# Block attention and a mixture of experts on one core: the order of attention's work on GpSimd, PE, ScalarE and VectorE is changed

## The chip, the core and the metric

One Trainium2 chip, one core. TensorE (PE) multiplies, ScalarE (ACT) computes exponentials and casts, VectorE (DVE) reduces and adds, GpSimd (POOL) splits operands, SyncE (SP) issues the loads and stores. The metric is device microseconds of one execution; a profiled execution has in addition a span, from its first to its last instruction.

## What is computed

Causal attention by blocks of 64 over 4 batches x 8 heads, sequence 576, head size 64, and then four experts (512 to 1024 to 512) on the 2304 tokens, all in float32:

```python
scores = scale * np.matmul(q, k.transpose(0, 1, 3, 2))
mask = block_i >= block_j                      # blocks of 64 positions
scores = np.where(mask, scores, -1000000000.0)
attn = np.exp(scores - np.max(scores, axis=-1, keepdims=True))
attn = attn / (np.sum(attn, axis=-1, keepdims=True) + 1e-09)
attn_out = np.matmul(attn, v)                  # -> x [2304, 512]
p = domain_probs / (domain_probs.sum(-1, keepdims=True) + 1e-09)
for e in range(4):
    h = np.maximum(x @ w1[e], 0.0)
    out += p[:, e:e + 1] * (h @ w2[e])
```

## The kernel before

Every float32 operand of a matmul is split in two parts of the type fp32r, a high part (a cast) and a low part (the difference), and a product is three matmuls (low-high, high-low, high-high), or two where one operand holds both parts side by side.

Attention takes two heads at a time, a pair: 16 pairs, numbered t. The 576 rows of a pair are five chunks c: four of 128 rows, and a fifth with the 64 tail rows of both heads. For a pair the steps are:

- GpSimd, `split_qk` (L306): scales q (L313), casts k and q (L315, L318), subtracts k_lo and q_lo (L321, L322). `split_v` (L325): casts and low parts of v (L331, L337).
- PE, `scores` (L659): the products of a chunk, into two banks of PSUM; a bank pair is free again when ScalarE has done the exponentials of the chunk two before.
- VectorE, `row_max` (L506), then ScalarE, `exp` (L408): probabilities and their sums.
- PE, `transpose_probs` (L683): the probabilities are turned by a matmul with the identity, in eight fills (`FILLS`, L196) that use two banks by turns; ScalarE, `transposed_hi` (L421), and VectorE, `transposed_lo` (L524), split each fill and free its bank.
- PE, `attend` (L695): the probabilities times v, in parts n = 0 (rows below 256, both heads, bank 6), 1 (the other rows of head 0, bank 7) and 2 (the other rows of head 1, bank 6). ScalarE's `move_output` (L426) moves one half across partitions, VectorE's `add_output` (L530) adds the two halves.
- VectorE, `inverse` (L516): the inverse sums; GpSimd, `spread_inverse` (L341): widens them; PE, `fill_inverse` (L715): turns them into banks 7 and 6, from where VectorE's `scale_output` (L540) multiplies the output.
- ScalarE, `x_hi_of` (L433), and GpSimd, `x_lo_of` (L350): the split of the finished output for the experts.

These are pipelined. Each engine runs its own list `turn(t, ...)`, once for each t, with pairs t, t-1 and t-2 in it: PE computes scores of pair t among the transposes and products of pair t-1; the inverse sums of pair t-2 are filled at the turn's beginning. Operands have two buffers, r = t % 2. The order within an engine is the order of the calls in its `turn`, by hand; engines wait for each other by counting semaphores, and a waiting instruction holds all that is behind it on its engine. GpSimd's turn is short:

```python
def turn(t, r, m, older=True, before=True, after=True):   # GpSimd, L379
    if older:
        x_lo_of(t - 2, r)
    if before:
        spread_inverse(t - 1, 1 - r)
    if after:
        split_qk(t + 1, 1 - r, m + r)
    split_v(t, r, m)
```

`split_qk(p)` waits for its loads and for the scores of pair p-2 (it overwrites their operands); `split_v(p)` for its load and the last product of pair p-2; `x_lo_of(p)` for `x_hi_of(p)` on ScalarE, which waits for `scale_output(p)`; `spread_inverse(p)` for `inverse(p)` and for the fill of pair p-1. SP's queue loads q and k of pair p after the split of pair p-2 and then v after its split of v, in that order.

After attention the weights of the first expert are split by GpSimd (`split_weights`, L357; the first four groups may start when the scores are done), and the experts run in 24 units of 384 rows: eight groups of up-products (L728) and down-products (L817), with ScalarE's and VectorE's split of the hidden values between. The first group's up-products (`first_up`, L733) are spread over PE's last turn of attention.

Of the kernel before, what the change touches and what calls it, by code (L numbers as in the profile page):

```python
# [19 lines left out]
def block_attention_moe(nc, q_d, k_d, v_d, gates_d, w_d, out_d):  # L20
# [3 lines left out]
    PAIRS, _, S = k_d.shape  # L24
# [27 lines left out]
    with ctx:  # L52
# [156 lines left out]
        def parts_of(c):  # L209
            return (0, 1) if c < FULL else (0,)  # L210
# [84 lines left out]
        def _(pool):  # L295
# [82 lines left out]

            def turn(t, r, m, older=True, before=True, after=True):  # L379

                if older:
                    x_lo_of(t - 2, r)
                if before:
                    spread_inverse(t - 1, 1 - r)
                if after:
                    split_qk(t + 1, 1 - r, m + r)
                split_v(t, r, m)

            turn(0, 0, 0, older=False, before=False)
            turn(1, 1, 0, older=False)  # L390
            with pool.Fori(1, PAIRS // 2 - 1) as i:
# [14 lines left out]
        @block.scalar  # L406
        def _(act):
            def exp(p, r, c, parts=None):  # L408
                act.wait_ge(max_ready, CHUNKS * p + c + 1)
                for h in parts or parts_of(c):  # L410
                    for f in FILLS_OF[c]:
                        if h in FILLS[f][1]:
                            wait(act, t_filled[f % 2], fills(p - 1, f))
                    src = scores_of(c, r, h)
                    dst = probs[c][:, h, 0:(c + 1) * P if c < FULL else S]
                    if c == FULL:
                        dst = dst.rearrange("p (a b) -> p a b", a=2)
                    nc.scalar.activation(dst, src, ACT.Exp, bias=neg_max[:, c, h:h + 1],  # L418
                                         accum_out=prob_sum[:, r, c, h:h + 1]).then_inc(exp_done, 1)

            def transposed_hi(p, f):  # L421
                act.wait_ge(t_filled[f % 2], fills(p, f))
                src, dst = t_probs(f, pT_hi)
                nc.scalar.copy(dst, src).then_inc(t_hi[f % 2], 1)  # L424

            def move_output(n, p):  # L426
                act.wait_ge(x_done[n], p + 1)
                for h in heads_of_part[n]:
                    at, size, words = place_of(n, h)
                    nc.scalar.copy(x_moved[h * D:(h + 1) * D, at:at + size],  # L430
                                   banks[(1 - h) * D:(2 - h) * D, X_BANK[n], words:words + size]).then_inc(x_lo_moved[n], 1)

            def x_hi_of(p, r):  # L433
                act.wait_ge(x_scaled, p + 1)
                nc.scalar.copy(x_hi[:, bass.ds(x_offset(p), S)], x_sum[:, r, :]).then_inc(x_hi_out, 1)  # L435

            act.wait_ge(qk_loaded[0], 32)
            nc.scalar.mul(q_hi[0][:, :], q_raw[0][:, :], SCALE).then_inc(first_hi, 1)
            nc.scalar.copy(k_hi[0][:, :], k_raw[0][:, :]).then_inc(first_hi, 1)

            def hidden_hi(n, g, first):
                step = GROUPS * n + g
                act.wait_ge(up_done, step + 1)
                if not (first and g < 2):
                    act.wait_ge(down_done, TILES * (step - 1))
                bank = FIRST_UP_BANK if first and g == 0 else UP_BANK[g % 2]
                nc.scalar.activation(h_hi[g % 2], banks[:, bank, 0:UNIT], ACT.Relu).then_inc(h_hi_ready, 1)  # L447

            def turn(t, r, older=True, before=True, now=True):
                if before:  # L450
                    transposed_hi(t - 1, 4)
                    move_output(0, t - 1)
                if now:
                    exp(t, r, 0)
                if before:
                    transposed_hi(t - 1, 5)
                if now:
                    exp(t, r, 1, (0,))
                if before:
                    transposed_hi(t - 1, 6)  # L460
                if now:
                    exp(t, r, 1, (1,))
                if before:
                    transposed_hi(t - 1, 7)
                if not now:
                    hidden_hi(0, 0, True)
                if older:
                    x_hi_of(t - 2, r)
                if now:
                    exp(t, r, 2)  # L470
                    transposed_hi(t, 0)
                    exp(t, r, 3, (0,))
                    transposed_hi(t, 1)
                if before:
                    move_output(1, t - 1)
                if now:
                    exp(t, r, 3, (1,))
                if before:
                    move_output(2, t - 1)
                if now:  # L480
                    transposed_hi(t, 2)
                    transposed_hi(t, 3)
                    exp(t, r, 4)

            act.wait_ge(zeroed, 2)
            turn(0, 0, older=False, before=False)
            turn(1, 1, older=False)
            with act.Fori(1, PAIRS // 2 - 1) as i:
                turn(2 * i, 0)
                turn(2 * i + 1, 1)  # L490
            turn(PAIRS - 2, 0)
            turn(PAIRS - 1, 1)
            turn(PAIRS, 0, now=False)
            x_hi_of(PAIRS - 1, 1)

            def unit(n, first=False):
                for g in range(1 if first else 0, GROUPS):
                    hidden_hi(n, g, first)

            unit(0, first=True)  # L500
            with act.Fori(1, E * UNITS) as n:
                unit(n)

        @block.vector
        def _(dve):
# [65 lines left out]
                                               h_hi[g % 2].bitcast(F32), ALU.max,  # L571
                                               ALU.subtract).then_inc(h_lo_ready, 1)

            def turn(t, r, before=True, now=True):
                if now:
                    row_max(t, r, 0)
                if before:
                    inverse(t - 1, 1 - r)
                    transposed_lo(t - 1, 4)
                if now:  # L580
                    row_max(t, r, 1)
                if before:
                    add_output(0, t - 1, 1 - r)
                    transposed_lo(t - 1, 5)
                    transposed_lo(t - 1, 6)
                if now:
                    row_max(t, r, 2)
                if before:
                    transposed_lo(t - 1, 7)
                if not now:  # L590
                    hidden_lo(0, 0, FIRST_UP_BANK)
                if now:
                    row_max(t, r, 3)
                    transposed_lo(t, 0)
                    row_max(t, r, 4)
                    transposed_lo(t, 1)
                if before:
                    add_output(1, t - 1, 1 - r)
                    add_output(2, t - 1, 1 - r)
                if now:  # L600
                    transposed_lo(t, 2)
                    transposed_lo(t, 3)
                if before:
                    scale_output(t - 1, 1 - r)

            turn(0, 0, before=False)
            turn(1, 1)
            with dve.Fori(1, PAIRS // 2 - 1) as i:
                turn(2 * i, 0)
                turn(2 * i + 1, 1)  # L610
            turn(PAIRS - 2, 0)
            turn(PAIRS - 1, 1)
            turn(PAIRS, 0, now=False)

            def add_tiles(n, u, e):
                for t in range(TILES):
# [42 lines left out]
        def _(pe):  # L659
# [83 lines left out]
            def turn(t, r, older=True, before=True, now=True):  # L743
                if before:
                    transpose_probs(t - 1, 2)
                    transpose_probs(t - 1, 3)
                if older:
                    fill_inverse(t - 2, r)
                if now:
                    scores(t, r, 0)  # L750
                if not now:
                    first_up((0,))
                if before:
                    transpose_probs(t - 1, 4)
                    attend(0, t - 1, 1 - r, 0)
                    attend(0, t - 1, 1 - r, 1)
                if now:
                    scores(t, r, 1)
                if before:
                    transpose_probs(t - 1, 5)  # L760
                if not now:
                    first_up((1,))
                if before:
                    transpose_probs(t - 1, 6)
                if now:
                    scores(t, r, 2)
                if before:
                    transpose_probs(t - 1, 7)
                if not now:
                    first_up((2, 3))  # L770
                if now:
                    scores(t, r, 3)
                    transpose_probs(t, 0)
                if before:
                    attend(1, t - 1, 1 - r, 0)
                if now:
                    scores(t, r, 4)
                    transpose_probs(t, 1)
                if before:
                    attend(2, t - 1, 1 - r, 1)  # L780

# [88 lines left out]
```

## Time and profile before

| | us |
|---|---|
| median of three runs | 1091.34 (1090.66 to 1094.52) |
| the profiled execution | 1089.74 |
| its span | 1087.5 |

| engine | busy us | share of the span |
|---|---|---|
| PE | 1033.9 | 95% |
| VectorE | 346.4 | 32% |
| ScalarE | 272.9 | 25% |
| GpSimd | 258.4 | 24% |

Times in a row count from the span's start. Pair 1's scores start at 16.43 us, pair 15's at 255.50 us, the experts' first product at 274.06 us. The granted clock of PE is given as a share of its full rate. In a wait's row the engine after the arrow is the one whose work came last; in a timeline's row the bracket says how long the engine was idle before the instruction and for whom.

### The profile page before, as it was taken

Reading aid. Unit: us, or ns where it says so; the run is one execution under the profiler, and the core shown is the slowest. Engines: PE = TensorE matmul, PEld = TensorE weight load, DVE = VectorE, ACT = ScalarE, POOL = GpSimd, SP = SyncE. Lnnn points to the kernel's source line nnn. Section 1 sums busy time; section 2 is a strip of 40 time slices with the busy share of each in tenths; the row PEclk is TensorE's granted clock in tenths of the full one; section 3 lists DMA queues with packets and bytes.
Section 4 is the critical chain, followed back from the end, with each engine's and each line's share of the span. In section 5 each row is a group of like instructions: output and inputs, shape, how many; then the busy total and the mean of one; then the engine's idle time right before and its main releaser. Section 6 shows DMA issues by size and latency. Waiting matters only on the chain.

```text
span 1087.5 us, 15844 instructions
## 1 busy us (share of the span) xinstructions
PE 1033.9 (95%) x5608; PEld 924.4 (85%) x5608; DVE 346.4 (32%) x629; ACT 272.9 (25%) x691; POOL 258.4 (24%) x245
## 2 busy tenths in 40 slices
PE   8888788978899999999999999999999999999998
PEld 6676666766799999999999999999999999999997
DVE  5766766666411121211222111212111222122121
ACT  6666666666211111111111111111111111111110
POOL 6364646455810000180000006300000360000000
PEclk9878968698999999999999999999999999999999
DMA  3212121121310000040000002100000110000000
GB/s 130 72 35 70 37 68 56 49 78 48 117 39 1 0 0 0 0 136 20 1 0 0 0 0 87 67 0 0 0 0 0 39 39 29 0 29 29 29 29 30
DMA packets 14274, 36.98 MB, mean 34 GB/s; under 512 B 1712, under 2 KB 1712, under 8 KB 14256
## 3 DMA queue, kind: packets, MB, share of 16 engines
q1 hardware_dynamic: 14256, 36.74, 10.2%
q8 instruction: 11, 0.18, 0.1%
q14 instruction: 7, 0.06, 0.0%
HBM read 32.02 MB, written 4.72 MB: 34 GB/s over the span
## 4 chain that ended last, share of the span: by engine, by line
PE 83%; POOL 6%; issue 5%; DVE 3%; ACT 2%; POOLq 1%; ACTq 0%; DVEq 0%
PE banks L728 37%; PE banks L817 36%; PE banks L672 3%; PE banks L709 3%; PE banks L690 3%; POOL q_lo L322 2%; POOL v_split L337 1%; DVE pT_lo L527 1%; POOL q_hi L318 1%; POOL q_raw L313 1%; POOL inv_wide L346 1%; ACT x_hi L435 1%; POOL v_split L331 1%; DVE x_sum L537 1%; PE banks L784 1%
## 5 line engine op out<-in xcount | busy, mean ns | idle before, releaser
L817 PE MATMUL banks<-w_hi,h 128*128 128x512 f32 x1152 | 385.9, 389 | 1.4 <-DVE h L570 1.4
L570 DVE SCALAR_TENSOR_TENSOR h<-banks,h 128x384 fp32r<-128x384 f32 x192 | 106.9, 557 | 635.8 <-ACT h L447 635.7
L447 ACT ACTIVATE h<-banks 128x384 fp32r<-128x384 f32 x192 | 94.8, 494 | 697.4 <-PE banks L728 697.4
L728 PE MATMUL banks<-x_lo,w_hi 128*128 (+1 forms) x768 | 260.0, 339 | 1.7 <-POOL w_lo L376 1.7
L728 PE MATMUL banks<-x_hi,w_hi 128*128 (+1 forms) x768 | 259.8, 338 | 0.0
L728 PE MATMUL banks<-x_hi,w_lo 128*128 (+1 forms) x768 | 259.8, 338 | 0.0
L817 PEld LDWEIGHTS banks<-w_hi,h 128*128 128x128 f32 x1152 | 216.2, 188 | 39.4 <-DVE h L570 1.8
L817 PE MATMUL banks<-w_lo,h 128*128 128x512 f32 x576 | 224.1, 389 | 0.0
L373 POOL TENSOR_SCALAR w_hi<-w_raw 128x1024 fp32r<-128x1024 f32 x32 | 33.5, 1048 | 503.1 <-PE banks L817 500.6
L728 PEld LDWEIGHTS banks<-x_lo,w_hi 128*128 128x128 f32 x768 | 144.0, 188 | 9.2 <-POOL w_lo L376 1.9
L728 PEld LDWEIGHTS banks<-x_hi,w_lo 128*128 128x128 f32 x768 | 144.0, 187 | 7.5
L728 PEld LDWEIGHTS banks<-x_hi,w_hi 128*128 128x128 f32 x768 | 144.0, 188 | 0.0
L817 PEld LDWEIGHTS banks<-w_lo,h 128*128 128x128 f32 x576 | 108.0, 188 | 14.9
L709 PE MATMUL banks<-pT_lo,v_split 128*128 128x320 f32 (+3 forms) x224 | 69.9, 329 | 15.7 <-DVE pT_lo L527 9.0
L418 ACT ACTIVATE probs<-banks,neg_max 128x128 f32<-128x128 f32 (+2 forms) x144 | 79.7, 556 | 7.3 <-DVE neg_max L510 6.6
L690 PE MATMUL banks<-ident,probs 128*128 128x128 f32 x400 | 75.6, 319 | 5.2 <-DVE pT_lo L527 5.2
L376 POOL TENSOR_TENSOR w_lo<-w_raw,w_hi 128x1024 fp32r<-128x1024 f32 x32 | 76.6, 2395 | 2.7
L424 ACT CAST pT_hi<-banks 128x384 fp32r<-128x384 f32 (+2 forms) x128 | 61.7, 494 | 62.0 <-PE banks L690 61.0
L527 DVE TENSOR_TENSOR pT_lo<-banks,pT_hi 128x384 fp32r<-128x384 f32 (+2 forms) x128 | 71.7, 571 | 14.7 <-ACT pT_hi L424 11.2
L690 PEld LDWEIGHTS banks<-ident,probs 128*128 128x128 f32 x400 | 50.4, 159 | 23.8 <-issue 11.3
L709 PEld LDWEIGHTS banks<-pT_lo,v_split 128*128 128x128 f32 x224 | 50.1, 224 | 20.2 <-DVE pT_lo L527 10.3
L510 DVE TENSOR_REDUCE neg_max<-banks 128x2 f32<-128x256 f32 (+1 forms) x64 | 52.6, 822 | 45.7 <-PE banks L672 44.3
(63 smaller groups left out, 694.8 us busy)
## 6 DMA issues: line engine op xcount, KB each, us to landing
w_raw<-w SPq DMA_DIRECT2D x32, 512.0 KB, 3.3
q_raw<-q SPq DMA_DIRECT2D x16, 320.0 KB, 3.3
v_raw<-v SPq DMA_DIRECT2D x16, 320.0 KB, 3.0
k_raw<-k SPq DMA_DIRECT2D x16, 288.0 KB, 3.7
out<-total SPq DMA_DIRECT2D x18, 256.0 KB, 2.0
gate_raw<-domain_probs SPq DMA_DIRECT2D x1, 36.0 KB, 5.5
```

Of the source, the lines that this page charges most:

```text
L373: nc.gpsimd.tensor_scalar(w_hi[:, g, :, :], w_raw[:, slot, :, :], 1.0, 1.0, ALU.mult, ALU.mult).then_inc(w_hi_done, 1)
L376: nc.gpsimd.tensor_tensor(w_lo[:, g, :, :], w_raw[:, slot, :, :], w_hi[:, g, :, :].bitcast(F32), ALU.subtract).then_inc(w_ready, 1)
L418: nc.scalar.activation(dst, src, ACT.Exp, bias=neg_max[:, c, h:h + 1], accum_out=prob_sum[:, r, c, h:h + 1]).then_inc(exp_done, 1)
L424: nc.scalar.copy(dst, src).then_inc(t_hi[f % 2], 1)
L447: nc.scalar.activation(h_hi[g % 2], banks[:, bank, 0:UNIT], ACT.Relu).then_inc(h_hi_ready, 1)
L510: nc.vector.reduce_max(neg_max[:, c, :], banks[:, b:b + 2, 0:(c + 1) * P], AX.X, negate=True).then_inc(max_ready, 1)
L527: nc.vector.tensor_tensor(dst, src, t_probs(f, pT_hi)[1].bitcast(F32), ALU.subtract).then_inc(t_drained[f % 2], 1)
L570: nc.vector.scalar_tensor_tensor(h_lo[g % 2], banks[:, bank, 0:UNIT], 0.0, h_hi[g % 2].bitcast(F32), ALU.max, ALU.subtract).then_inc(h_lo_ ...
L690: last = nc.tensor.transpose(banks[:, T_BANK[f % 2], at:at + P], probs[c][:, h, j * P:(j + 1) * P], ident[:, :])
L709: last = nc.tensor.matmul(banks[:, X_BANK[n], words + start - lo:words + hi - lo], v_split[r][:, h, j, :], b[:, h, j, start:hi], start=j = ...
L728: last = nc.tensor.matmul(banks[:, bank, 0:UNIT], a[:, g, 0, c * P:(c + 1) * P], b[:, bass.ds(c * N + UNIT * u, UNIT)], start=c == 0 and i ...
L817: last = nc.tensor.matmul(banks[:, t, :], a[g % 2][:, rows], b[:, g, 1, :], start=g == 0 and i == 0, stop=g == GROUPS - 1 and i == 2)
```

## The change

No instruction is added or taken away; the order of the calls in the four `turn` functions changes.

- GpSimd: `split_qk(t + 1)` comes first, then `x_lo_of(t - 2)`, `spread_inverse(t - 1)`, and at the end `split_v(t + 1)` where `split_v(t)` stood; `split_v(0)` is made before the first turn.
- ScalarE: both heads of `exp` 1 and of `exp` 3 are done in one go; `move_output` 0 comes after `transposed_hi` 7, `move_output` 1 and 2 after `exp` 3; `x_hi_of` comes after `exp` 2 and `transposed_hi(t, 0)`.
- VectorE: `transposed_lo` 3 and `scale_output` of the pair go into the next turn, behind its first row maximum; `inverse` comes behind `transposed_lo(t, 0)`, `add_output` 0 behind `row_max` 3.
- PE: `fill_inverse(t - 2)` comes behind the scores of chunk 0; the two heads of `attend` 0 are taken apart, behind transposes 5 and 6; `transpose_probs(t, 1)` comes ahead of `attend` 1.

```diff
@@ GpSimd
             def turn(t, r, m, older=True, before=True, after=True):
 
+                if after:
+                    split_qk(t + 1, 1 - r, m + r)
                 if older:
                     x_lo_of(t - 2, r)
                 if before:
                     spread_inverse(t - 1, 1 - r)
                 if after:
-                    split_qk(t + 1, 1 - r, m + r)
-                split_v(t, r, m)
-
+                    split_v(t + 1, 1 - r, m + r)
+
+            split_v(0, 0, 0)
             turn(0, 0, 0, older=False, before=False)
@@ ScalarE
             def turn(t, r, older=True, before=True, now=True):
                 if before:
                     transposed_hi(t - 1, 4)
+                if now:
+                    exp(t, r, 0)
+                if before:
+                    transposed_hi(t - 1, 5)
+                if now:
+                    exp(t, r, 1)
+                if before:
+                    transposed_hi(t - 1, 6)
+                    transposed_hi(t - 1, 7)
                     move_output(0, t - 1)
-                if now:
-                    exp(t, r, 0)
-                if before:
-                    transposed_hi(t - 1, 5)
-                if now:
-                    exp(t, r, 1, (0,))
-                if before:
-                    transposed_hi(t - 1, 6)
-                if now:
-                    exp(t, r, 1, (1,))
-                if before:
-                    transposed_hi(t - 1, 7)
                 if not now:
                     hidden_hi(0, 0, True)
+                if now:
+                    exp(t, r, 2)
+                    transposed_hi(t, 0)
                 if older:
                     x_hi_of(t - 2, r)
                 if now:
-                    exp(t, r, 2)
-                    transposed_hi(t, 0)
-                    exp(t, r, 3, (0,))
                     transposed_hi(t, 1)
+                    exp(t, r, 3)
                 if before:
                     move_output(1, t - 1)
-                if now:
-                    exp(t, r, 3, (1,))
-                if before:
                     move_output(2, t - 1)
                 if now:
                     transposed_hi(t, 2)
@@ VectorE
-            def turn(t, r, before=True, now=True):
+            def turn(t, r, older=True, before=True, now=True):
                 if now:
                     row_max(t, r, 0)
                 if before:
-                    inverse(t - 1, 1 - r)
+                    transposed_lo(t - 1, 3)
+                if older:
+                    scale_output(t - 2, r)
+                if now:
+                    row_max(t, r, 1)
+                if before:
                     transposed_lo(t - 1, 4)
-                if now:
-                    row_max(t, r, 1)
-                if before:
-                    add_output(0, t - 1, 1 - r)
                     transposed_lo(t - 1, 5)
+                if now:
+                    row_max(t, r, 2)
+                if before:
                     transposed_lo(t - 1, 6)
-                if now:
-                    row_max(t, r, 2)
-                if before:
                     transposed_lo(t - 1, 7)
                 if not now:
                     hidden_lo(0, 0, FIRST_UP_BANK)
                 if now:
                     row_max(t, r, 3)
+                if before:
+                    add_output(0, t - 1, 1 - r)
+                if now:
                     transposed_lo(t, 0)
+                if before:
+                    inverse(t - 1, 1 - r)
+                if now:
+                    transposed_lo(t, 1)
                     row_max(t, r, 4)
-                    transposed_lo(t, 1)
                 if before:
                     add_output(1, t - 1, 1 - r)
                     add_output(2, t - 1, 1 - r)
                 if now:
                     transposed_lo(t, 2)
-                    transposed_lo(t, 3)
-                if before:
-                    scale_output(t - 1, 1 - r)
...
             turn(PAIRS, 0, now=False)
+            scale_output(PAIRS - 1, 1)
@@ PE
                 if before:
                     transpose_probs(t - 1, 2)
                     transpose_probs(t - 1, 3)
+                if now:
+                    scores(t, r, 0)
                 if older:
                     fill_inverse(t - 2, r)
-                if now:
-                    scores(t, r, 0)
                 if not now:
                     first_up((0,))
                 if before:
                     transpose_probs(t - 1, 4)
+                if now:
+                    scores(t, r, 1)
+                if before:
+                    transpose_probs(t - 1, 5)
                     attend(0, t - 1, 1 - r, 0)
-                    attend(0, t - 1, 1 - r, 1)
-                if now:
-                    scores(t, r, 1)
-                if before:
-                    transpose_probs(t - 1, 5)
+                if now:
+                    scores(t, r, 2)
                 if not now:
                     first_up((1,))
                 if before:
                     transpose_probs(t - 1, 6)
-                if now:
-                    scores(t, r, 2)
-                if before:
+                    attend(0, t - 1, 1 - r, 1)
                     transpose_probs(t - 1, 7)
                 if not now:
                     first_up((2, 3))
                 if now:
                     scores(t, r, 3)
                     transpose_probs(t, 0)
+                    transpose_probs(t, 1)
                 if before:
                     attend(1, t - 1, 1 - r, 0)
                 if now:
                     scores(t, r, 4)
-                    transpose_probs(t, 1)
                 if before:
                     attend(2, t - 1, 1 - r, 1)
```

## Rows read from the trace of the kernel before

**Rows 1.** The page: busy time of the engines; the granted clock in 40 slices.

```profile
PE 1033.9 (95%) x5608; PEld 924.4 (85%) x5608; DVE 346.4 (32%) x629; ACT 272.9 (25%) x691; POOL 258.4 (24%) x245
...
PEclk9878968698999999999999999999999999999999
```

**Rows 2.** Stretches: length, busy time of each engine, granted clock, DMA share, GB/s.

```profile
16.43:255.50 239.07, 201.15 (x1346) 164.34 (x1346) 161.71 (x309) 154.34 (x436) 128.99 (x150) 0.83 0.19 62
255.50:274.06 18.56, 14.36 (x96) 12.06 (x97) 12.54 (x26) 10.87 (x31) 10.47 (x13) 0.82 0.00 1
274.06:1087.50 813.44, 806.74 (x4078) 738.02 (x4078) 164.88 (x283) 99.55 (x202) 109.90 (x65) 1.00 0.07 24
...
16.43:29.87 13.44, 11.89 (x97) 9.80 (x97) 10.75 (x21) 11.22 (x32) 8.14 (x10) 1.00 0.34 108
...
131.84:150.19 18.35, 14.72 (x97) 12.16 (x97) 12.04 (x24) 10.89 (x31) 9.50 (x12) 0.81 0.16 52
150.19:169.77 19.58, 17.12 (x97) 14.21 (x98) 10.58 (x19) 10.83 (x30) 10.58 (x14) 0.65 0.16 49
169.77:184.75 14.98, 12.19 (x99) 9.84 (x98) 12.13 (x26) 11.17 (x33) 8.41 (x10) 1.00 0.20 63
```

**Rows 3.** Waits from 0 to 340 us: total, times, longest.

```profile
POOL x_lo L354 <- ACT x_hi L435: 112.2, 14, 10.5
...
PE banks L721 <- DVE x_sum L537: 14.7, 15, 1.0
...
PE banks L672 <- POOL q_lo L322: 6.7, 8, 1.2
...
PE banks L709 <- POOL v_split L337: 6.5, 7, 1.3
```

**Rows 4.** GpSimd's timeline, one turn: start, duration, line, operation.

```profile
177.47 1.45 POOL L354 TENSOR_TENSOR x_lo<-x_sum,x_hi 128x576 f32 x1 [6.39 <-ACT x_hi L435]
178.88 0.63 POOL L346 TENSOR_SCALAR inv_wide<-inv_sum 128x512 f32<-128x512 f32 x1
179.46 0.73 POOL L313 TENSOR_SCALAR q_raw<-q_raw 128x640 f32<-128x640 f32 x1
...
183.07 1.55 POOL L322 TENSOR_TENSOR q_lo<-q_raw,q_hi 128x640 fp32r<-128x640 f32 x1
...
185.55 1.68 POOL L337 TENSOR_TENSOR v_split<-v_raw,v_split 128x320 fp32r<-128x320 f32 x2
```

**Rows 5.** PE's timeline, four instructions that PE idled before.

```profile
21.59 0.41 PE L690 MATMUL banks<-ident,probs 128*128 128x128 f32 x2 [0.46 <-DVE pT_lo L527]
...
29.20 0.63 PE L721 MATMUL banks<-ident,inv_wide 128*128 128x128 f32 x4 [0.98 <-DVE x_sum L537]
...
152.92 0.55 PE L709 MATMUL banks<-pT_lo,v_split 128*128 128x256 f32 x1 [1.48 <-DVE pT_lo L527]
...
184.75 0.33 PE L672 MATMUL banks<-k_lo,q_hi 64*128 64x128 f32 x2 [0.92 <-POOL q_lo L322]
```

**Rows 6.** ScalarE's timeline: the cast x_hi of the same turn.

```profile
176.27 0.67 ACT L435 CAST x_hi<-x_sum 128x576 f32 x1
```

**Rows 7.** VectorE's small addition in two turns, and GpSimd beside the second.

```profile
171.45 0.17 DVE L519 TENSOR_SCALAR sum_eps<-prob_sum 128x10 f32<-128x10 f32 x1
...
256.66 0.60 DVE L519 TENSOR_SCALAR sum_eps<-prob_sum 128x10 f32<-128x10 f32 x1
...
256.38 1.68 POOL L337 TENSOR_TENSOR v_split<-v_raw,v_split 128x320 fp32r<-128x320 f32 x2
```

**Rows 8.** GpSimd's first weights, PE's first product with them; v's first loads.

```profile
270.52 1.05 POOL L373 TENSOR_SCALAR w_hi<-w_raw 128x1024 fp32r<-128x1024 f32 x1
271.65 2.35 POOL L376 TENSOR_TENSOR w_lo<-w_raw,w_hi 128x1024 fp32r<-128x1024 f32 x1
...
274.06 0.54 PE L728 MATMUL banks<-x_lo,w_hi 128*128 128x384 f32 x1 [1.66 <-POOL w_lo L376]
...
v_raw<-v SPq DMA_DIRECT2D x2, 320.0 KB, 5.6
```

More of the change, by code:

```diff
@@ L451, in turn @@
                     transposed_hi(t - 1, 4)
-                    move_output(0, t - 1)
                 if now:
@@ L457, in turn @@
                 if now:
-                    exp(t, r, 1, (0,))
+                    exp(t, r, 1)
                 if before:
                     transposed_hi(t - 1, 6)
-                if now:
-                    exp(t, r, 1, (1,))
-                if before:
                     transposed_hi(t - 1, 7)
+                    move_output(0, t - 1)
                 if not now:
                     hidden_hi(0, 0, True)
+                if now:
+                    exp(t, r, 2)
+                    transposed_hi(t, 0)
                 if older:
@@ L577, in turn @@
                 if before:
-                    inverse(t - 1, 1 - r)
-                    transposed_lo(t - 1, 4)
+                    transposed_lo(t - 1, 3)
+                if older:
+                    scale_output(t - 2, r)
                 if now:
@@ L582, in turn @@
                 if before:
-                    add_output(0, t - 1, 1 - r)
+                    transposed_lo(t - 1, 4)
                     transposed_lo(t - 1, 5)
-                    transposed_lo(t - 1, 6)
                 if now:
@@ L588, in turn @@
                 if before:
+                    transposed_lo(t - 1, 6)
                     transposed_lo(t - 1, 7)
@@ L601, in turn @@
                     transposed_lo(t, 2)
-                    transposed_lo(t, 3)
-                if before:
-                    scale_output(t - 1, 1 - r)
-            turn(0, 0, before=False)
-            turn(1, 1)
+            turn(0, 0, older=False, before=False)
+            turn(1, 1, older=False)
             with dve.Fori(1, PAIRS // 2 - 1) as i:
@@ L754, in turn @@
                     transpose_probs(t - 1, 4)
-                    attend(0, t - 1, 1 - r, 0)
-                    attend(0, t - 1, 1 - r, 1)
                 if now:
@@ L760, in turn @@
                     transpose_probs(t - 1, 5)
+                    attend(0, t - 1, 1 - r, 0)
+                if now:
+                    scores(t, r, 2)
                 if not now:
```

## The prediction

> **What bounds the kernel now.** The page's engine shares come first: PE is busy 95% of the span, so whatever helps must take idle time or slow work off PE; the granted clock by slices then shows that the first quarter of the span is the only part in which the clock is not full [rows 1]. The windows by stage confirm the split [rows 2]. From 274.06 us to the end PE is busy 806.74 of 813.44 us at a clock of 1.00; the change does not touch that. In the fourteen attention turns from 16.43 to 255.50 us (a turn runs from the first scores of one pair to the first scores of the next) PE is busy 201.15 of 239.07 us at a clock of 0.83. The mean turn is 239.07 / 14 = 17.08 us.
>
> Single turns come in kinds [rows 2]. The turn at 169.77 us has the full clock throughout and takes 14.98 us with 12.19 us of PE work, so 2.8 us are idle. The turn at 131.84 us takes 18.35 us at a mean clock of 0.81 and the one at 150.19 us 19.58 us at 0.65. The clock has two levels, 1.2 and 2.4 GHz, so 0.65 means that about 70% of that turn ran at the lower one. What PE did before such a fall: at 150.19 us it started scores after a wait for GpSimd's split (the longest of eight such waits), and the next product, at 152.92 us, again came after 1.48 us of idling [rows 3, 5]. So idle gaps close together cost twice: themselves, and the slow stretch behind them.
>
> Where do the gaps come from? The list of waits names three for PE [rows 3]: the fill of the inverse sums waits 15 times, 14.7 us in all, for the output's addition; scores wait 8 times, 6.7 us, for q_lo; the first product waits 7 times, 6.5 us, for v_split. The last two are GpSimd's, although GpSimd itself idles 112.2 us in 14 waits for x_hi. Its timeline shows why [rows 4]: in its queue the split of the next pair stands behind x_lo of an older pair (177.47 us) and the spread sums (178.88 us). So q_raw starts only at 179.46 us and q_lo ends at 183.07 + 1.55 = 184.62 us; scores start 0.13 us later, at 184.75 us [rows 5]. x_lo waits for ScalarE's x_hi (176.27 us, rows 6), which stands in the middle of the turn. That makes a loop that fixes the turn: scores at 169.77 us, x_hi 6.5 us later, its cast 0.67 and the gap to x_lo 0.53, GpSimd 184.62 - 177.47 = 7.15, hand-over 0.13; together 14.98 us, exactly the full-clock turn.
>
> **Part 1: GpSimd's order.** split_qk moves to the front of its turn, ahead of x_lo and spread_inverse; split_v is made one pair earlier, at the end. The instructions stay the same. The loop above is cut: split_qk(t+1) now waits for loads and for the scores of pair t-1, all done before turn t begins. Ahead of it on GpSimd stands split_v(t), which waits for the last product of pair t-2, the end of PE's turn t-1. From there: v_split 185.55 + 1.68 - 184.62 = 2.61 us, then the split 184.62 - 179.46 = 5.16 us [rows 4], ready about 7.8 us into a turn whose end needs it at 12 or more: slack 4 us. split_v(t) itself is now due a whole turn later. Both waits (6.7 + 6.5 us over 15 of the turns) go, and nothing of GpSimd is late next: its work is 8.41 us in the turn at 169.77 us [rows 2]. SP's queue keeps its order; its loads wait for qk_ready and v_ready of two pairs before. The v load of pair p is let go about 2.6 us into turn p-2 and is used a turn and a half later; a load lands within 6 us [rows 8]. Cost nothing.
>
> At the start, split_v(0) now stands ahead of split_qk(1). The v load was issued at 2.61 us and lands 5.6 us later, about 8.2 us [rows 8]; plus 2.61 and 5.16 gives 16.0 us, against scores of pair 1 at 16.43 us. The cover is 0.4 us; without it the cost is at most some 1 us. I take 0.
>
> **Part 2: PE's fill of the inverse sums** moves behind the scores of the new pair. Those scores (about 0.6 us, and now ready) fill most of the 0.98 us that PE idled at 29.20 us and in every turn since [rows 5]. The stall falls to 0 to 0.4 us. It also postpones scale_output on VectorE; the first product of the next pair, which waits for x_scaled, is moved later with it (behind two transposes and scores 1), so that wait is covered by about 1.3 us of PE work.
>
> **Part 3: two heads' products apart, ScalarE's and VectorE's order.** No instruction is added. The transposes that stalled PE 0.46 us at 21.59 us, waiting for pT_lo [rows 5], now have a product between them and their predecessor. ScalarE keeps both heads of an exponential together and moves output later; VectorE makes row maxima first.
>
> **The sum per turn.** The trace has no turn with a free GpSimd and the new order; it has a near one. The turn at 16.43 us ran at the full clock with no wait for GpSimd, since x_lo was not yet in its queue: 13.44 us [rows 2]. Take off its two stalls that parts 2 and 3 fill, 0.98 and 0.46 us: 12.00 us, about PE's own work (11.89 busy there, 12.19 at 169.77 us). So the lower bound is 12.0. The upper bound is 13.44, the row as it stands, for the case that the stalls only change their place: in the turn at 169.77 us VectorE is busy 12.13 us and ScalarE 11.17 [rows 2], so three engines that wait for each other in order have almost no slack. I take the middle, 12.7. A turn with so few gaps keeps the full clock, as the turn at 16.43 us did. Fourteen turns: 14 x 12.7 = 177.8, a gain of 61.3 us (71.1 at 12.0; 50.9 at 13.44).
>
> **The last turn** runs from 255.50 us to the first product of the MLP at 274.06 us, which waits for w_lo [rows 2, 8]. split_v(15) is gone from GpSimd's list there, but x_lo and spread_inverse remain. x_hi ended 7.2 us after scores in the turn at 169.77 us; now two more operations (exponential 2, transposed 0) are ahead of it, and I estimate 9.1 us. Then 0.53 gap, 1.45, 0.63 [rows 4, 6], and the weights' split from 270.52 us to w_lo's end at 271.65 + 2.35 = 274.00 us, 3.48 us [rows 8]: 15.2 instead of 18.56 us, gain 3.4 (5.3 with x_hi at 7.2; 1.5 if x_hi slips by two more). Behind that point 813.44 us stay; scale_output(15) stands at the end of VectorE's list, where it stood in effect.
>
> Sum against the profiled execution: 1089.74 - 61.3 - 3.4 = 1025.0. The median of the runs shown is 1.6 us above that execution: **1027 us**. With the bounds: 1015 (12.0, 5.3) to 1039 (13.44, 1.5).
>
> **A rule that speaks against it.** The small addition of 1e-9 to the sums took 0.17 us at 171.45 us, and 0.60 us at 256.66 us [rows 7]: it ended at 257.26 us, just where the first of GpSimd's two operations that began at 256.38 us (1.68 us for both) ended, 257.22 us. So VectorE stood still until GpSimd's instruction was over. The Trainium skill, SBUF — State Buffer, section "SBUF: two separate sides", states that VectorE and GpSimd share one port pair that is held for a whole instruction while the other blocks. By that rule, too, a longer GpSimd instruction makes a longer stop, and the trace agrees (0.60 against 0.17 us).
>
> **Rivals.**
> A: *VectorE stops behind x_lo.* inverse now sits in the middle of VectorE's turn, close to when x_lo (1.45 us, rows 4) starts. If they meet, VectorE, with 12.13 us of work, stops up to 1.4 us a turn; with some 1.0 us of it reaching PE, 13.7 us a turn: 14 x 1.0 = 14 us worse, 1041. For it: the stop in rows 7. Against: by my order inverse comes shortly before x_lo. Chance 0.17.
> B: *the clock still falls now and then.* If five of fourteen turns keep gaps close together, each costs what rows 2 show, 18.35 against 14.98, some 3.3 us: 16 us worse, 1043. Chance 0.14.
> C: *another wait takes GpSimd's place* and the turn stays at the old full-clock 14.98 us: 14 x 2.1 = 29 us gained, 3.4 at the end, 1059. ScalarE's order is the candidate: both output moves now stand behind exponential 3. Against: its 11.17 us of work. Chance 0.07.
> D: *slower: the clock stays low.* If the turn's boundary kept two gaps like those before 152.92 us in every turn, every turn would look like the one at 150.19 us: 14 x 19.58 = 274.1, 35 us worse, 1125. It decides from the point where the mean turn exceeds 17.08 us, that is, where most turns fall below about 0.85 of the clock. Against: the gaps that precede the fall are the very ones removed. Chance 0.04.
> E: *it does not do what it says:* split_qk stays late, because split_v ahead of it in the queue waits for PE's last product. It would need the 7.8 us of part 1 to exceed a turn; then 1091. Chance 0.03.
>
> **How the numbers follow.** Forecast 0.55. Below 1015 I see no room, since PE's work alone takes 12.0 us a turn. The range reaches to A and B: 1014 to 1048. A measurement of this kernel can tell about 0.5%, 5.5 us; every case but D and E lies further below than that: faster 0.93, same 0.03, slower 0.04.
>
> **What would show it.** In the profile after: q_lo ends mid-turn and no PE wait on L672 names GpSimd; GpSimd's wait before x_lo shrinks to a few us a turn; PE's wait before the fill is under 0.5 us; turns of 12 to 13.4 us at a clock of 1.00 from the second on; the end part from the first MLP product stays near 813 us. It is wrong if the clock falls in the middle turns (B, D), if sum_eps lasts over a microsecond (A), or if a wait for ScalarE or VectorE of a microsecond or more appears in each turn (C).

## The result and the profile after

The changed kernel takes 1009.19 us (median; 1009.05 to 1009.30), the kernel before 1091.0, now over four runs: a ratio of 0.925, 95% interval 0.922 to 0.927. The sign was forecast; the gain was larger than forecast, 81.8 us instead of 64, and the time lies below the range.

The page of the changed kernel, to be held against [rows 1]: the engines' busy time, and the granted clock in 40 slices, which now is at 90% or more in every slice.

```profile
PE 991.5 (98%) x5608; PEld 897.0 (89%) x5608; DVE 338.9 (34%) x629; ACT 267.9 (27%) x691; POOL 258.6 (26%) x245
...
PEclk9999999999999999999999999999999999999999
```

Stretches of the changed kernel (columns as in [rows 2]): the fourteen turns, the last turn, the experts; then the second of the fourteen turns and one from the middle.

```profile
16.53:179.52 162.99, 159.39 (x1339) 137.12 (x1339) 151.40 (x304) 148.57 (x433) 131.88 (x154) 1.00 0.28 89
179.52:194.41 14.89, 12.27 (x103) 10.35 (x102) 13.65 (x29) 12.45 (x36) 7.64 (x9) 1.00 0.00 0
194.41:1007.40 812.99, 806.75 (x4078) 738.23 (x4078) 166.90 (x284) 99.06 (x202) 109.90 (x65) 1.00 0.07 24
...
27.58:38.86 11.28, 11.28 (x99) 9.84 (x98) 10.53 (x22) 10.33 (x31) 9.05 (x11) 1.00 0.29 89
97.47:109.18 11.71, 11.43 (x97) 9.84 (x96) 10.93 (x23) 10.69 (x32) 9.49 (x13) 1.00 0.26 81
```

The fourteen turns went from 239.07 to 162.99 us, the last one from 18.56 to 14.89, the experts from 813.44 to 812.99. Nearly everything is in the turns: 76.1 of 80.1 us of span. A turn from the middle takes 11.7 us, and PE is idle in it for 0.28 us; the second turn has no idle time and takes 11.28 us.

Waits of the changed kernel up to 200 us (total, times, longest), for [rows 3]. The scores' wait for q_lo and the product's wait for v_split are gone from the list; GpSimd waits less than a third as long for x_hi.

```profile
POOL x_lo L354 <- ACT x_hi L437: 32.1, 14, 7.1
...
PE banks L723 <- DVE x_sum L534: 4.4, 14, 0.9
```

One turn on GpSimd, PE and VectorE (start, duration, line, operation), for [rows 4, 5, 7]: the split ends at 103.67 + 1.55 = 105.22 us for scores that start at 109.18 us; the fill waits 0.28 us; the small addition takes 0.16 us and is over before x_lo starts.

```profile
103.67 1.55 POOL L322 TENSOR_TENSOR q_lo<-q_raw,q_hi 128x640 fp32r<-128x640 f32 x1
107.17 1.44 POOL L354 TENSOR_TENSOR x_lo<-x_sum,x_hi 128x576 f32 x1 [1.95 <-ACT x_hi L437]
...
98.41 0.63 PE L723 MATMUL banks<-ident,inv_wide 128*128 128x128 f32 x4 [0.28 <-DVE x_sum L534]
...
106.79 0.16 DVE L516 TENSOR_SCALAR sum_eps<-prob_sum 128x10 f32<-128x10 f32 x1
```

### The profile page after: what moved, and what is told of

It reads as the page before. It is cut to its first block, busy times and chain, and to the rows that moved or that the text cites. A ratio compares the mean times of both kernels' runs of the same rounds, so it can differ in the third digit from the quotient of the medians.

```text
span 1007.4 us, 15825 instructions
## 1 busy us (share of the span) xinstructions
PE 991.5 (98%) x5608; PEld 897.0 (89%) x5608; DVE 338.9 (34%) x629; ACT 267.9 (27%) x691; POOL 258.6 (26%) x245
## 4 chain that ended last, share of the span: by engine, by line
PE 85%; ACT 7%; DVE 4%; issue 3%; POOL 1%; DVEq 0%; ACTq 0%; POOLq 0%
PE banks L730 40%; PE banks L818 39%; ACT probs L420 3%; PE banks L692 2%; PE banks L674 2%; DVE x_sum L534 1%; PE banks L711 1%; DVE neg_max L507 1%; ACT x_moved L432 1%; ACT pT_hi L426 1%; ACT x_hi L437 1%; PE banks L785 1%; DVE pT_lo L524 1%; PE banks L723 1%; DVE x_sum L543 0%
## 5 line engine op out<-in xcount | busy, mean ns | idle before, releaser
L692 PE MATMUL banks<-ident,probs 128*128 128x128 f32 x400 | 64.0, 285 | 0.5 <-DVE pT_lo L524 0.5
L711 PE MATMUL banks<-pT_lo,v_split 128*128 128x320 f32 (+3 forms) x224 | 60.5, 290 | 0.7 <-DVE x_sum L534 0.7
L711 PE MATMUL banks<-pT_hi,v_split 128*128 128x320 f32 (+3 forms) x224 | 55.3, 293 | 0.0
L692 PEld LDWEIGHTS banks<-ident,probs 128*128 128x128 f32 x400 | 43.2, 142 | 12.7 <-DVE pT_lo L524 7.4
```

The lines of the kernel that those rows point to most:

```text
L692: last = nc.tensor.transpose(banks[:, T_BANK[f % 2], at:at + P], probs[c][:, h, j * P:(j + 1) * P], ident[:, :])
L711: last = nc.tensor.matmul(banks[:, X_BANK[n], words + start - lo:words + hi - lo], v_split[r][:, h, j, :], b[:, h, j, start:hi], start=j = ...
```

## The experiments

### The change in two: GpSimd's order, and the rest

GpSimd's new order in the kernel before, and GpSimd's old order in the changed kernel (the code is cut to the calls that move; `split_v(0)` ahead of the first turn comes with e1 and goes with e2):

```diff
 e1: the kernel before            e2: the changed kernel
+split_qk(t + 1, ...)            -split_qk(t + 1, ...)
 x_lo_of(t - 2, r)                x_lo_of(t - 2, r)
 spread_inverse(t - 1, ...)       spread_inverse(t - 1, ...)
-split_qk(t + 1, ...)            -split_v(t + 1, ...)
-split_v(t, r, m)                +split_qk(t + 1, ...)
+split_v(t + 1, ...)             +split_v(t, r, m)
```

> The kernel before with GpSimd's new order alone. Theory 1 (GpSimd's loop set the turn, and once it is cut the clock stays full): a turn as the one at 16.43 us of the kernel before, 13.44 us, so 14 x 3.64 = 51 us and about 3 at the end less than before, near 1037 us, clock 1.00 in attention. Rival (the remaining gaps, 0.98 us before the fill above all, still pull the clock down): turns of 16 us and more, 1070 us or above. Second rival (the orders of the other engines add nothing): as the changed kernel, near 1010 us.

Measured: 1038.2 us (ratio to before 0.953, 0.952 to 0.955). 

> The changed kernel with GpSimd's old order. Theory 1: the loop from scores through x_hi, x_lo and the split to the next scores is there again, and longer than 14.98 us, since x_hi comes later on ScalarE (8.6 us after scores in the changed kernel instead of 6.5): 16.5 to 17.5 us a turn at the full clock, more where the clock falls; 1080 to 1110 us in all, no gain over before. Rival (the three other orders carry a good part of the gain themselves): 1050 us or below.

Measured: 1124.9 us, slower than before (1.033, 1.030 to 1.037). Stretches of the one (a middle turn) and the other (all its turns), then waits of the other:

```profile
86.21:100.00 13.79, 12.15 (x98) 9.85 (x98) 11.16 (x23) 10.89 (x32) 9.54 (x12) 1.00 0.22 69
```

```profile
15.49:285.32 269.83, 199.79 (x1339) 172.57 (x1340) 158.90 (x306) 150.83 (x437) 128.58 (x151) 0.79 0.17 55
...
POOL x_lo L354 <- ACT x_hi L435: 139.1, 14, 11.0
...
PE banks L672 <- POOL q_lo L322: 69.7, 14, 5.2
```

So GpSimd's order is the key: alone it gives 51 us (the kernel before took 1089.4 us beside it), with a turn of 13.8 us at the full clock, close to the 13.44 of the turn at 16.43 us that the prediction leaned on. The rest gives 29 us on top of it, and without it costs 35: x_hi comes later, the split behind it too, and PE waits 5 us a turn for q_lo, with a clock of 0.79. The expectation for e2 had the direction but not that fall of the clock: the run lies 15 us above its range, with turns of 19.3 us (269.83 / 14).

### PE's part

```diff
 e3 (PE's turn)                   e4 (PE's turn)
+fill_inverse(t - 2, r)           attend(0, t - 1, 1 - r, 0)
 scores(t, r, 0)                 +attend(0, t - 1, 1 - r, 1)
-fill_inverse(t - 2, r)           scores(t, r, 2)
                                  transpose_probs(t - 1, 6)
                                 -attend(0, t - 1, 1 - r, 1)
                                  transpose_probs(t - 1, 7)
```

> The changed kernel with the fill of the inverse sums ahead of the scores of chunk 0 again. By the prediction's part 2: the stall before the fill goes from 0.28 back to about 0.98 us, 15 times, 10 us more: 1020 us, clock still full. Rival (PE is not what sets the turn; ScalarE and VectorE do, and PE's stall only moves): under 3 us more, 1012 us.

Measured: 1023.7 us, 14.5 us more than the changed kernel. 

> The changed kernel with head 1 of the first product right behind head 0. By the prediction's part 3: transposes 6 and 7 then stand close together and 7 waits for pT_lo as at 21.59 us of the kernel before, 0.46 us a turn, 15 times: 7 us more, 1016 us. Rival (VectorE is far enough ahead at full clock): within 1 us of the changed kernel, 1009 to 1010 us.

Measured: 1011.35 us, 2.2 us more. A middle turn of the run with the fill first, and PE's two waits in such a turn; then, from the first 215 us, the transposes' wait for pT_lo in e1 and in e4, and a turn of e4 without idle time:

```profile
80.89:93.64 12.75, 11.67 (x97) 9.81 (x96) 11.04 (x22) 10.79 (x33) 9.54 (x12) 1.00 0.23 75
...
83.60 0.36 PE L711 MATMUL banks<-pT_lo,v_split 128*128 128x256 f32 x1 [0.20 <-DVE x_sum L548]
92.98 0.63 PE L723 MATMUL banks<-ident,inv_wide 128*128 128x128 f32 x4 [0.88 <-DVE x_sum L534]
...
PE banks L692 <- DVE pT_lo L529: 7.7, 15, 1.2
...
PE banks L692 <- DVE pT_lo L524: 0.5, 2, 0.3
...
27.78:39.27 11.49, 11.49 (x97) 9.85 (x97) 10.69 (x22) 10.26 (x31) 9.09 (x12) 1.00 0.31 86
```

The place of the fill is worth about 1 us a turn, more than the 0.7 that the prediction's stall gave. The two heads apart are worth 2.2 us in all, a third of what was expected: the transposes' stall does not come back. With GpSimd's order alone it is there in every turn (7.7 us in 15 waits); with the heads together it is as absent as in the changed kernel (0.5 us in 2 waits). So it was not taking the heads apart that removed it, but another of the moves. A candidate that was not tried by itself: in e1 the addition of output 0 (0.87 us at 89.98 us) stands on VectorE ahead of the pT_lo that these transposes wait for, and in the changed kernel it comes later. Fill and heads, each taken back by itself, make 17 of the 29 us. Which of the other places on PE, ScalarE and VectorE carry the remaining 12, that stall among it, is open: their orders depend on each other (an older order on one of them can wait for work that PE's new order has behind it), so this was not tried one by one.

### What sets the turn of 11.7 us

```diff
 e7 (ScalarE's turn)
 exp(t, r, 1)
+x_hi_of(t - 2, r)
 transposed_hi(t - 1, 6)
...
 transposed_hi(t, 0)
-x_hi_of(t - 2, r)
 transposed_hi(t, 1)
```

> The changed kernel with the cast x_hi moved on ScalarE from between transposed 0 and 1 to before transposed 6, where ScalarE idles 0.36 and 0.18 us. Theory 2 (in the changed kernel the turn of 11.72 us is a loop of ScalarE and VectorE: exponential 2, x_hi, transposed 1, exponential 3, output moves, additions, row maxima; PE itself needs 11.45 us): the wait of 0.28 us before the fill goes, 11.45 to 11.5 us a turn, 13 turns, 3 us less: 1006 us. Rival (the wait before the fill is only the delay from the last product to its addition, and PE sets the turn): 1009 us as before.

Measured: 1001.39 us (ratio to before 0.920, 0.919 to 0.921), 7.8 us less than the changed kernel. A middle turn, and all turns:

```profile
95.48:106.76 11.28, 11.28 (x97) 9.83 (x97) 10.87 (x23) 10.54 (x32) 9.54 (x13) 1.00 0.26 84
17.05:174.43 157.38, 157.38 (x1340) 137.17 (x1341) 150.38 (x304) 145.68 (x431) 132.48 (x155) 1.00 0.29 92
```

PE has no idle time left in any of the fourteen turns, and a turn takes 11.28 us, as the second turn of the changed kernel did. That is the nearest to PE's own work that the runs show, and the wait of 0.28 us was the end of a loop of ScalarE and VectorE, as theory 2 said; its size was wrong, 0.43 us a turn instead of about 0.25. By the profiled executions 5.6 us of the gain lie in the fourteen turns (162.99 against 157.38) and some 2 us behind them. Removing a stall gives back more than its idle time. Set side by side, all at the clock of 1.00:

| kernel, turn | turn us | PE idle | places where PE idles | turn above 11.28 |
|---|---|---|---|---|
| x_hi early | 11.28 | 0 | 0 | 0 |
| changed, 97.47 | 11.71 | 0.28 | 1 | 0.43 |
| fill first, 80.89 | 12.75 | 1.08 | 2 | 1.47 |
| GpSimd alone, 86.21 | 13.79 | 1.64 | 5 | 2.51 |
| before, 169.77 [rows 2] | 14.98 | 2.79 | 6 | 3.70 |

The same matmuls are "busy" for 11.28 us in the first row and 12.19 in the last. In a stream a matmul's start hides the end of the one before it; ahead of a wait that end is exposed and counts as busy. Two rows of the changed kernel show how much that is:

```profile
98.87 0.27 PE L725 MATMUL banks<-ident,inv_sum 128*128 128x128 f32 x1
98.98 0.60 PE L692 MATMUL banks<-ident,probs 128*128 128x128 f32 x4
```

The first matmul is drawn for 0.27 us, and the next starts 0.11 us after it; if the next had to wait, 0.16 us more of the first would show as busy. By this estimate a stall costs its idle time and 0.16 us for each place: 0.44, 1.40, 2.44 and 3.75 us for the four lower rows of the table, against 0.43, 1.47, 2.51 and 3.70; in each of the last two rows one of the places is idle for less than 0.01 us. (The profile models the ends of matmuls, so 0.16 us says how it draws them.) The idle time of PE is therefore only part of a stall, here two thirds to three quarters of it, and a wait shorter than 0.16 us shows no idle time at all: the turn of e4 above has none and still takes 11.49 us (its six transposes at 34.20 us take 1.05 us, those of the changed kernel 0.88 at 104.29 us).

### The clock, apart from the gaps

```diff
 e5 (the kernel before, PE)
+filler(6, slot_bank(0, r))   # unused transposes, overwritten later
 fill_inverse(t - 2, r)
...
+filler(5, b)
 pe.wait_ge(qk_ready, p + 1)  # scores of chunk 0
 e9: besides, in attend
+filler(8, X_BANK[0])
 pe.wait_ge(v_ready, p + 1)
```

The unused transposes write into banks of PSUM, so each group also waits for its bank, as the work behind it does.

> The kernel before with eleven unused transposes of the identity a turn on PE, six ahead of the fill of the inverse sums and five ahead of the scores of chunk 0, both where PE stood idle; nothing else is moved, and their result is overwritten. Theory (idle gaps close together bring the clock down, and the low clock is a cost of its own beside the gaps): the clock stays near 1.00 in attention and every turn takes the full-clock 15.0 us of GpSimd's loop: 14 x 2.1 = 29 us less, near 1062 us, although PE has more to do. Rival (the clock follows something else, or the gap before the first product is enough): 1088 to 1100 us, clock about 0.8 as before.

Measured: 1084.36 us (0.996, 0.994 to 0.997). The loss of the clock shrank but did not end, and where a turn kept the full clock it took 16.14 us, not 15.0:

```profile
98.80:115.78 16.98, 14.69 (x108) 12.15 (x108) 11.80 (x23) 10.88 (x31) 9.47 (x12) 0.90 0.19 56
...
200.52:216.66 16.14, 13.56 (x107) 11.05 (x108) 11.38 (x22) 10.87 (x31) 9.49 (x12) 1.00 0.19 59
```

So the reading of the loop was wrong. 

> As the run with eleven unused transposes a turn in the kernel before, and eight more ahead of the first product, where PE idled 1.55 us a turn there. Theory 3 (at the full clock the loop of the kernel before closes not at the scores but at the first product, which waits for v_split: x_lo to the end of v_split 9.77 us, 0.25 to the product, 6.13 from the product to the next x_lo, 16.15 us a turn; the clock by itself is then worth only 17.08 - 16.15 = 0.93 us a turn): clock 1.00 in attention, 16.1 to 16.2 us a turn, 1075 to 1077 us. Rival (the loop takes 14.98 us, and the clock costs the other 2.1 us): 1060 to 1065 us.

Measured: 1072.69 us (0.985, 0.983 to 0.987), 2 us below the range of theory 3 and 8 above that of its rival. A middle turn, two of PE's waits in it, and two operations of GpSimd; then, of the kernel before, the v_split ahead of the product at 152.92 us, and the waits of first products from 0 to 340 us that [rows 3] don't show:

```profile
97.15:113.12 15.97, 14.43 (x115) 11.89 (x115) 11.62 (x23) 10.89 (x31) 9.50 (x12) 1.00 0.19 60
...
97.15 0.33 PE L677 MATMUL banks<-k_lo,q_hi 64*128 64x128 f32 x2 [0.26 <-POOL q_lo L322]
99.77 0.39 PE L715 MATMUL banks<-pT_lo,v_split 128*128 128x256 f32 x1 [0.49 <-POOL v_split L337]
...
105.92 1.44 POOL L354 TENSOR_TENSOR x_lo<-x_sum,x_hi 128x576 f32 x1 [6.20 <-ACT x_hi L435]
...
114.00 1.69 POOL L337 TENSOR_TENSOR v_split<-v_raw,v_split 128x320 fp32r<-128x320 f32 x2
...
150.99 1.68 POOL L337 TENSOR_TENSOR v_split<-v_raw,v_split 128x320 fp32r<-128x320 f32 x2
...
PE banks L709 <- DVE pT_lo L527: 9.0, 6, 1.6
```

With nineteen more transposes a turn the kernel is 17 us faster, and its clock is 1.00. The loop closes at the first product, through v_split: from the product at 99.77 us to x_lo 6.15 us, from there to the end of v_split (114.00 + 1.69) 9.77, to the next product 0.05, together 15.97 us; theory 3 had 0.25 for the 0.05. The wait at 152.92 us of [rows 5] names pT_lo, but v_split had ended at 152.67 us there, 0.25 us before the product. That distance is the same in thirteen turns of the kernel before, from the third on, while the one from pT_lo's end lies anywhere between 0.10 and 3.48 us; a wait's row names whatever finished last. So the first product waited for v_split 13 times, 15.5 us in all (9.0 under pT_lo's name, 6.5 under its own [rows 3]), more than PE waited for anything else in attention. From the fourth turn on, those of the kernel before that had the full clock took 14.98 to 15.77 us; each came right behind a turn of 17.7 us or more, in which GpSimd could get ahead.

### VectorE behind GpSimd

```diff
 e6 (VectorE's turn)
-inverse(t - 1, 1 - r)
 transposed_lo(t, 1)
+inverse(t - 1, 1 - r)
 row_max(t, r, 4)
```

> The changed kernel with the inverse sums one place later on VectorE, behind the low part of transposed 1, so that they begin while GpSimd's x_lo (1.44 us) runs. Rival A of the prediction (VectorE stands still until GpSimd's instruction is over): the small addition takes up to 1.4 instead of 0.16 us; row maximum 4 and the output's additions come later, 0.3 to 1.0 us a turn, 1014 to 1023 us. Otherwise: the addition stays at 0.16 us and the time at 1009 us.

Measured: 1015.14 us, 6.0 us more than the changed kernel; 12.19 us a turn. The low part of transposed 1, the addition behind it, and GpSimd beside them:

```profile
97.02 0.69 DVE L524 TENSOR_TENSOR pT_lo<-banks,pT_hi 128x512 fp32r<-128x512 f32 x1 [0.30 <-ACT pT_hi L426]
97.63 0.85 DVE L516 TENSOR_SCALAR sum_eps<-prob_sum 128x10 f32<-128x10 f32 x1
...
97.02 1.44 POOL L354 TENSOR_TENSOR x_lo<-x_sum,x_hi 128x576 f32 x1 [1.87 <-ACT x_hi L437]
```

The addition of ten columns took 0.85 us instead of 0.16 and ended at 98.48 us, when x_lo did (98.46). Rival A is a true mechanism, and the changed kernel misses it by 0.2 us (106.79 + 0.16 against 107.17). The rule of the Trainium skill, SBUF — State Buffer, section "SBUF: two separate sides", by which GpSimd, or a VectorE instruction in a 2-port mode or with two SBUF inputs, holds the shared port pair for its whole instruction while the other blocks, agrees with the trace (that the addition runs in such a mode no run here shows). Not all of the 6.0 us is that stop: in its new place ahead of the addition, the low part of transposed 1 also has to wait 0.30 us for its high part, so of the 1.0 us by which this part of VectorE's turn grew, 0.7 is the stop. The kernel before had such stops too: there the addition took 0.34 to 0.60 us for twelve of the sixteen pairs. In the changed kernel it takes 0.16 us for fifteen, and 2.04 us for the last.

### v of the same pair, and the ends

```diff
 e10 (GpSimd's turn)              e11 = e7 and (GpSimd)
 spread_inverse(t - 1, 1 - r)    +split_weights(0, 0, 0)
-split_v(t + 1, 1 - r, m + r)     turn(PAIRS - 1, ...)
+split_v(t, r, m)                 for g in range(1, GROUPS): ...
 e8 = e11 and (VectorE): the gates are computed behind the first turn
```

> The changed kernel in which GpSimd splits v of the same pair at the end of its turn, as before, and not of the next; split_qk stays in front. Theory: x_lo starts 9.7 us after the scores, and 1.44 + 0.61 + 2.57 + 0.25 us later, 14.6 us, the product could start, which PE reaches at 15.0 us: hidden by 0.4 us, so within 1 us of the changed kernel, 1009 to 1010 us. Rival (v_split binds the loop again): 0.5 us or more a turn, 1016 us or above.

Measured: 1011.6 us, 2.4 us more, which neither said: its turns take 11.73 us as before, but the last turn has split_v(15) on GpSimd again, and PE waits 4.10 us for w_lo instead of 1.51. So of GpSimd's two moves it is split_qk in front that cuts the loop; v a pair earlier saves only at the end. 

> As the run before, and besides: the gates are computed on VectorE behind attention's first turn, and the split of the experts' first weight group stands ahead of GpSimd's last turn of attention. The changed kernel idles 1.51 us for w_lo before the first expert product and 1.45 us before the first down-product, which waits behind the gates: together up to 3 us less than the run before, 1003 us by theory 2, 1006 us by its rival. If the gates only delay the first turns instead: no gain.

Measured: 1003.18 us, in the median 1.8 us more than e7 (the two ranges overlap): the gates delay the first full turn, where PE waits 1.73 us in one place and the clock falls to 0.88, and so they eat the gain at the end, where PE's waits for w_lo and ahead of the first down-product are gone.

```profile
16.24:30.37 14.13, 12.29 (x92) 10.53 (x93) 11.78 (x26) 9.98 (x31) 8.54 (x12) 0.88 0.35 112
...
20.04 1.07 PE L692 MATMUL banks<-ident,probs 128*128 128x128 f32 x4 [1.73 <-ACT probs L421]
```

> The changed kernel with x_hi early on ScalarE, as in the run that took 1001.4 us, and the split of the experts' first weight group ahead of GpSimd's last turn of attention; the gates stay where they are. If the gates were what ate the gain of the run with both, PE's wait of 1.13 us for w_lo before the first expert product goes: 1 to 1.4 us less, 1000.2 us. If the weights' split delays x_lo and the spread sums of the last turns instead: 1001 us or above.

Measured: 1000.39 us (0.918, 0.917 to 0.920), 8.8 us less than the changed kernel: the lowest median here, by the two moves together. It is 1.0 us below e7, with ranges that overlap, but the wait of 1.13 us for w_lo is gone from its trace.

## Why the prediction was wrong

**The step that failed** is the sum per turn. It stood at 12.7 us with 12.0 as the lower bound; the fourteen turns took 162.99 / 14 = 11.64. That is 177.8 - 163.0 = 14.8 of the 17.8 us by which the forecast was too high. Two things in it were wrong. First, the bound: "take off its two stalls", 0.98 and 0.46 us, left 12.00, "about PE's own work (11.89 busy there, 12.19 at 169.77 us)". Busy time is no measure of PE's own work; the run with x_hi early shows 11.28 us for it. The turn at 16.43 us would have shown it before: it has idle time in four places, so by the estimate above 13.44 - 1.55 idle - 4 x 0.16 = 11.25 us. Second, the choice of the middle: of what parts 2 and 3 could save, at most 1.44 us a turn by idle time, the sum kept 0.74, and it put the other places on PE, ScalarE and VectorE at nothing. Measured, all that comes on top of GpSimd's order is worth 13.79 - 11.71 = 2.08 us a turn. The reason given, three engines with 11.17 to 12.19 us busy, so almost no slack, rested on one turn; over all fourteen the mean busy time of VectorE and ScalarE was 11.55 and 11.02 us before (161.71 / 14, 154.34 / 14) and 10.81 and 10.61 after.

**The smaller rest** of the 17.8 us: 1.6 from the median of before, which was added though the changed kernel's median is its profiled time; 0.3 in the last turn (15.2 forecast, 14.89 measured), 0.5 in the experts, 0.3 in what lies around the span, the rest rounding.

**Part 1, GpSimd's order: right in effect, wrong in the loop.** q_lo ends 4 us before it is needed, as worked out. But the loop of before was said to close at the scores, in 14.98 us; it closes at the first product, in 16 us (e5, e9). The agreement "exactly the full-clock turn" was luck of the one turn chosen, and the prediction counted 7 waits for v_split, 6.5 us, where there were 13, 15.5 us. The sum did not rest on this, since it took the turn at 16.43 us instead, and e1 confirms that row: 13.8 us a turn and 1038 us, against 1037 worked out. At the start nothing was lost, as forecast: scores of pair 1 at 16.53 instead of 16.43 us. But the cover of 0.4 us is as thin as it was called: in the profiled execution of e7, with the same order on GpSimd, those scores waited 1.38 us for q_lo.

**The clock.** It stays full, as forecast. Of the 51 us of GpSimd's order, 17 are reached by filling PE's gaps in the kernel before, which gives the full clock with the loop uncut (e9); the other 34 need the loop cut.

**Part 2, the fill:** right, 0.28 us idle against "0 to 0.4"; but worth 14.5 us and not 10: with the fill first, PE idles 0.80 us more a turn, in one place more, and the exposed ends come on top. **Part 3:** the 0.46 us stall is gone, but not through the two heads, which are worth 2.2 us: with them together again it stays away (e4). Which move removed it stays open.

**The rivals.** B and C did not come; C's candidate, ScalarE's order, does set the turn, at 11.7 us and not at 15. A did not come, by 0.2 us a turn. D's price is seen in e2: with the old GpSimd order the other three orders alone lose 35 us at a clock of 0.79. E is ruled out by q_lo's end. The range's low end, 1014 us, followed from the bound of 12.0 us and fell with it.

## What to carry to other kernels

A lower bound for a stage comes from the start-to-start distances of its engine's instructions in a stretch without waits, not from busy time and not from a turn less its idle time; where no such stretch is at hand, take off the exposed end at each idle place too. Where each engine runs its own written order, look for the one loop through all of them, and test where it closes, as a wait's row may name the wrong engine; the other orders paid here only once it was cut (29 us with it, 35 us lost without). Then look for the next loop: one cast moved into another idle gap gave 7.8 us more.

## What the runs showed of the hardware

Nineteen useless transposes a turn made the kernel before 1.5% faster (1072.7 against 1090.0 us), because PE kept its full clock; eleven, which left one gap of 1.55 us a turn, raised the clock of a turn to 0.90 only. An addition of ten columns on VectorE took 0.85 instead of 0.16 us when it ran into a GpSimd instruction, and ended with it. A stall of PE cost a third to a half more than the idle time that the trace shows for it, by about 0.16 us for each place where it idles.
